# Attention, routed experts and a gated MLP on one core: the last stage's spatial products ordered by halves of the tokens, its output rows right behind them, its weights split beside the first batch

### What is the reference?

```python
def _moe2_ref(x, w_in, g_ln, w_sg, b_sg, w_out):
    h = x @ w_in
    h = 0.5 * h * (1.0 + np.tanh(c * (h + 0.044715 * h ** 3)))
    u, v = (h[..., :d_ff // 2], h[..., d_ff // 2:])
    v_n = (v - mu) / np.sqrt(var + 1e-06) * g_ln
    v_s = np.einsum('ts,bsd->btd', w_sg, v_n) + b_sg[None, :, None]
    gated = u * v_s
    return (x + gated @ w_out).astype(np.float32)
```

### Which lines change?

The spatial products, and the gating behind them, go through all four feature tiles of the first 288 tokens and then of the rest. Output rows 0 and 1 wait for the four gated pieces of the first half alone and follow the spatial products directly; the transposes of the next batch are put between the rows. The weights have a buffer of their own (`w_raw`) and are split in nine pieces during the first batch. The first batch of `y` is loaded tile by tile, with a semaphore each, and scaled and split alternately. A GELU on one column is placed at the stage's start. Results are stored in three parts (rows 0 and 1, rows 2 and 3, the tail). The batch loop is written out, and `prob` is read without a copy.

```diff
+    def mix(i):
+        half, c = divmod(i, DC)
+        return c, half, slice(HALF * half, HALF * half + HALF)
+    def halves_for(t):
+        return DC if P * t + rows(t) <= HALF else 2 * DC
+    STORES = ((0, 2), (2, FULL), (FULL, QT))
...
     @block.sync
-        load(0, 0)
-        for n, (raw, parts, cols, at) in enumerate(staged):
-            sp.dma_start(raw, io["dense"][:, at:at + cols.stop - cols.start]).then_inc(w_raw[n], 16)
+        for t in range(QT):
+            r = rows(t)
+            sp.dma_start(y[0][0:r, t, :], batch_rows(io["y_rows"], 0, P * t, r)).then_inc(first_loaded[t], 16)
+        sp.dma_start(w_raw[:, AT_SG:], io["dense"][:, IN_COLS + AT_SG:DENSE]).then_inc(raw_loaded[0], 16)
+        sp.dma_start(w_raw[:, 0:AT_SG], io["dense"][:, IN_COLS:IN_COLS + AT_SG]).then_inc(raw_loaded[1], 16)
...
     @block.scalar
-        y_high(0)
-        for n, (raw, parts, cols, at) in enumerate(staged):
-            act.wait_ge(w_raw[n], 16)
-            nc.scalar.copy(parts[0][:, cols], raw).then_inc(w_high_done, 1)
+        nc.scalar.activation(warm[:], ident[:, 0:1], ACT.Gelu_apprx_tanh)
+        for t in range(QT):
+            y_high(0, t)
...
-                    if n == 0:
-                        act.wait_ge(w_split, 1)
                     nc.scalar.activation(v[0:r, n, :], bank[0:r, 0:G], ACT.Gelu_apprx_tanh).then_inc(a_out, 1)
...
+                if b == 0 and 2 <= n < 2 + QT:
+                    w_high(n - 2)
+                if b == 0 and n >= A_ITEMS - DC:
+                    w_high(n - A_ITEMS + DC + QT)
...
     @block.vector
+        for t in range(QT):
+            r = rows(t)
+            dve.wait_ge(first_loaded[t], 16)
+            nc.vector.tensor_scalar(y[0][0:r, t, :], y[0][0:r, t, :], prob[0:r, t:t + 1], None, ALU.mult).then_inc(y_scaled, 1)
+            if t > 0:
+                y_low(0, t - 1)
+        y_low(0, QT - 1)
...
-                if t > 1:
-                    v_low(b, t - 2)
+                if b == 0 and t > 0:
+                    w_low(t - 1)
             normalise(b, QT - 1)
...
+            add_row(b, 0)
+            add_row(b, 1)
+            if b + 1 < B:
+                y_low(b + 1, 0)
+                y_low(b + 1, 1)
+            add_row(b, 2)
+            if b + 1 < B:
+                y_low(b + 1, 2)
+                y_low(b + 1, 3)
+            add_row(b, 3)
+            if b + 1 < B:
+                y_low(b + 1, 4)
+            add_row(b, 4)
     @block.tensor
+        def row(b, t):
+            r = rows(t)
+            pe.wait_ge(gated_split, V_ITEMS * b + halves_for(t))
+            if QT * b + t >= 2:
+                pe.wait_ge(row_out, QT * b + t - (1 if t >= 2 else 0) if t >= 2 else QT * b)
+            for c in range(DC):
+                last = product(ps_r[0:r, t % 2, :], lambda p: gated_parts[p][:, c, P * t:P * t + r],
+                               lambda p: w_out[p][:, c, :], c == 0, c == DC - 1)
+            last.then_inc(row_done, 1)
...
+            row(b, 0)
+            row(b, 1)
+            if b + 1 < B:
+                turn_y(b + 1, 0)
+                turn_y(b + 1, 1)
+            row(b, 2)
+            if b + 1 < B:
+                turn_y(b + 1, 2)
+                turn_y(b + 1, 3)
+            row(b, 3)
+            if b + 1 < B:
+                turn_y(b + 1, 4)
+            row(b, 4)
```

More of the change, by code:

```diff
@@ L1204, in gmlp @@
     exponent = sb("exponent", [P, 1])
-    prob_b = sb("prob_b", [P, QT])
+    warm = sb("warm", [P, 1])
     ident, prob = route["ident"], route["prob"]
     w_in = [dense[part][:].rearrange("p (c f) -> p c f", c=DC) for part in ("high", "low")]
+    w_raw = sb("w_raw", [P, DENSE - IN_COLS])
     w_out_parts = [sb(f"w_out_{part}", [P, DC * D], F32R) for part in ("high", "low")]
@@ L1212, in gmlp @@
     g_ln, b_sg = sb("g_ln", [P, DC]), sb("b_sg", [P, S])
-    bias_loaded = sem("bias_loaded")
     ps_a = psum("ps_a", [P, 2, 512])
@@ L1216, in gmlp @@
     ps_r = psum("ps_r", [P, 2, 512])
+    first_loaded = [sem(f"first_loaded{t}") for t in range(QT)]
     y_loaded = [sem("y_loaded0"), sem("y_loaded1")]
+    raw_loaded, bias_loaded = [sem("raw_loaded0"), sem("raw_loaded1")], sem("bias_loaded")
+    w_high_done, w_split = sem("w_high_done"), sem("w_split")
     y_done, y_high_done = sem("y_done"), sem("y_high_done")
-    y_scaled, const_set, prob_copied = sem("y_scaled"), sem("const_set"), sem("prob_copied")
+    y_scaled, const_set = sem("y_scaled"), sem("const_set")
     a_done, a_out, y_split = sem("a_done"), sem("a_out"), sem("y_split")
@@ L1226, in gmlp @@
         sem("mixed"), sem("biased"), sem("gated"), sem("gated_high_done"), sem("gated_split"))
-    row_done, row_out, stored = sem("row_done"), sem("row_out"), sem("stored")
-    passed = sem("passed_g")
+    row_done, row_out, stored = sem("row_done"), sem("row_out"), [sem("stored0"), sem("stored1")]
     block = ctx.enter_context(nc.Block(no_gpsimd_drain=True))
[L1232 to L1237, removed]
@@ L1238, in gmlp @@
-    w_raw, w_high_done, w_split = [sem(f"w_raw{n}") for n in range(len(staged))], sem("w_high_done"), sem("w_split")
+    AT_SG = DC * D
     A_ITEMS = QT + 2 * DC
     V_ITEMS = 2 * DC
[L1242 to L1248, removed]
+    W_PIECES = [(w_sg_parts, slice(n * S, n * S + S), AT_SG + n * S) for n in range(QT)] + [
+        (w_out_parts, slice(n * D, n * D + D), n * D) for n in range(DC)]
@@ L1250, in y_bank @@
     def y_bank(t):
         return ps_a[:, t % 2, :] if t % 4 < 2 else ps_v[:, t % 2, :]
+    def mix(i):
[3 more added lines that the diff above has]
+        return DC if P * t + rows(t) <= HALF else 2 * DC
     def batch_rows(dram, b, at, n):
-        return dram[b * S + at:b * S + at + n, :] if isinstance(b, int) else dram[bass.ds(b * S + at, n), :]
+        return dram[b * S + at:b * S + at + n, :]
+    STORES = ((0, 2), (2, FULL), (FULL, QT))
@@ L1257, in _, with load @@
     @block.sync
     def _(sp):
-        def load(b, par):
+        def load(b):
+            par = b % 2
             sp.dma_start(y[par][:, 0:FULL, :], batch_rows(io["y_rows"], b, 0, FULL * P).rearrange("(t p) d -> p t d", p=P)).then_inc(y_loaded[par], 16)
             sp.dma_start(y[par][0:TAIL, FULL, :], batch_rows(io["y_rows"], b, FULL * P, TAIL)).then_inc(y_loaded[par], 16)
[L1263 to L1272, removed]
@@ L1277, in _ @@
         sp.dma_start(g_ln[:], io["g_ln"]).then_inc(bias_loaded, 16)
         sp.dma_start(b_sg[:], io["b_sg"].to_broadcast([P, S])).then_inc(bias_loaded, 16)
-        load(1, 1)
-        batches(sp, body)
+        load(1)
+        for b in range(B):
+            par = b % 2
+            for first, end in STORES:
+                sp.wait_ge(row_out, QT * b + end)
+                if end <= FULL:
+                    sp.dma_start(batch_rows(io["out"], b, P * first, P * (end - first)).rearrange("(t p) d -> p t d", p=P),
+                                 y[par][:, first:end, :]).then_inc(stored[par], 16)
+                else:
+                    sp.dma_start(batch_rows(io["out"], b, FULL * P, TAIL), y[par][0:TAIL, FULL, :]).then_inc(stored[par], 16)
+            if b + 2 < B:
+                sp.wait_ge(stored[par], 16 * len(STORES))
+                load(b + 2)
@@ L1282, in _ @@
+        for par in range(2):
+            sp.wait_ge(stored[par], 16 * len(STORES) * B // 2)
     @block.gpsimd
@@ L1285, in _, with scale @@
         pool.wait_ge(const_set, 1)
-        def body(b, par, k, last):
+        def scale(b):
+            par = b % 2
             pool.wait_ge(y_scaled, QT * b)
[L1290 to L1296, removed]
+            pool.wait_ge(y_loaded[par], 32 * ((b - 2) // 2 + 1 if par == 0 else b // 2 + 1))
+            for t in range(QT):
                 r = rows(t)
-                nc.gpsimd.tensor_scalar(y[par][0:r, t, :], y[par][0:r, t, :], prob_b[0:r, t:t + 1], None, ALU.mult).then_inc(y_scaled, 1)
+                nc.gpsimd.tensor_scalar(y[par][0:r, t, :], y[par][0:r, t, :], prob[0:r, QT * b + t:QT * b + t + 1], None, ALU.mult).then_inc(y_scaled, 1)
+        for b in range(B):
             for t in range(QT):
@@ L1302, in body, with y_high, w_high @@
                 nc.gpsimd.tensor_tensor(rstd[0:r, t:t + 1], var_eps[0:r, t:t + 1], exponent[0:r], ALU.pow).then_inc(rstd_done, 1)
-        batches(pool, body)
+            if b + 1 < B:
+                scale(b + 1)
     @block.scalar
     def _(act):
[L1308 to L1312, removed]
-        y_high(0)
-        for n, (raw, parts, cols, at) in enumerate(staged):
-            act.wait_ge(w_raw[n], 16)
-            nc.scalar.copy(parts[0][:, cols], raw).then_inc(w_high_done, 1)
-        def body(b, par, k, last):
+        def y_high(b, t):
+            r = rows(t)
+            act.wait_ge(y_done, QT * b + t + 1)
+            nc.scalar.copy(y_t[0][:, :, P * t:P * t + r], y_bank(t)[:, 0:DC * r].rearrange("p (c q) -> p c q", q=r)).then_inc(y_high_done, 1)
+        def w_high(n):
+            parts, cols, at = W_PIECES[n]
```

(178 more changed lines are left out.)

### What did one profiled run look like?

One profiled execution on the slowest core, in us unless ns is written; L12 is line 12 of the kernel. 1 busy time (PEld: TensorE's weight loads), 2 busy tenths in 40 slices (PEclk: granted clock), 3 DMA queues, 4 the chain that ended last, 5 costly groups with the idle time before them and its releaser, 6 DMA issues. The chain is left out here.

```text
span 992.1 us, 17262 instructions
## 1 busy us (share of the span) xinstructions
PE 909.2 (92%) x5956; PEld 708.0 (71%) x5956; DVE 674.9 (68%) x1299; ACT 564.2 (57%) x900; POOL 226.2 (23%) x218
## 2 busy tenths in 40 slices
PE   5999999999999960799999999999859999999996
PEld 2666766666676650688888888888649888797894
DVE  6888587777868522699999799999454435444252
ACT  4776466666656611699899799899443122132220
POOL 1312044133113213222222233222104013040000
PEclk9999899999999975799999999999979999999998
DMA  5223122322420640513545356301050020110101
GB/s 131 79 57 96 55 55 56 114 55 52 129 59 27 104 175 1 212 44 132 199 141 205 122 202 224 117 30 39 1 209 1 1 96 1 55 42 1 48 1 48
DMA packets 44220, 84.75 MB, mean 85 GB/s; under 512 B 8492, under 2 KB 17068, under 8 KB 43888
## 3 DMA queue, kind: packets, MB, share of 16 engines
q1 hardware_dynamic: 37408, 71.95, 23.6%
q0 software_dynamic: 5584, 9.74, 3.0%
q10 hardware_dynamic: 1152, 2.10, 0.7%
HBM read 71.34 MB, written 16.09 MB: 88 GB/s over the span
## 5 line engine op out<-in xcount | busy, mean ns | idle before, releaser
L439 ACT COPY probs_t<-ps_ring 128x512 f32<-128x512 f32 (+1 forms) x192 | 104.4, 560 | 86.7 <-PE ps_ring L494 58.5
L600 DVE TENSOR_REDUCE max_tau<-ps_s 128x1 f32<-128x576 f32 x144 | 107.7, 748 | 50.4 <-PE ps_s L471 46.6
L1067 DVE TENSOR_TENSOR up_low<-w,up_high 128x1024 fp32r<-128x1024 f32 x100 | 118.9, 1224 | 33.5 <-ACT up_high L977 29.9
L1071 DVE TENSOR_TENSOR down_low<-w,down_high 128x1024 fp32r<-128x1024 f32 x100 | 117.9, 1219 | 8.5 <-ACT down_high L999 7.5
L390 ACT ACTIVATE w<-ps_s,max_tau 128x576 f32<-128x576 f32 x144 | 107.5, 746 | 26.9 <-DVE max_tau L600 26.5
L977 ACT CAST up_high<-w 128x1024 fp32r x100 | 103.5, 1054 | 33.5 <-issue 18.4
L999 ACT CAST down_high<-w 128x1024 fp32r x100 | 104.8, 1056 | 19.6 <-PE ps_y L1127 19.6
L525 PE MATMUL ps_ring<-probs_t,v_pair 128*64 128x144 f32 x1280 | 95.3, 298 | 0.9 <-ACT probs_t L439 0.9
L525 PEld LDWEIGHTS ps_ring<-probs_t,v_pair 128*64 128x64 f32 x1280 | 78.5, 141 | 11.8 <-issue 10.2
L1125 PE MATMUL ps_h<-up_high,x_slot_t_high 128*128 128x512 f32 x200 | 82.1, 410 | 2.6 <-DVE x_slot_t_low L1075 2.6
L1125 PE MATMUL ps_y<-down_high,hidden_t_high 128*128 128x512 f32 x200 | 82.7, 413 | 1.3 <-ACT y_slot L1011 1.3
(11 more groups left out here) (207 smaller groups left out, 2048.8 us busy)
## 6 DMA issues: line engine op xcount, KB each, us to landing
w<-in_w SPq DMA_DIRECT2D x16, 2048.0 KB, 9.1
w<-in_q SPq DMA_DIRECT2D x32, 288.0 KB, 4.5
v_pair<-in_v SPq DMA_DIRECT2D x16, 256.0 KB, 2.8
x_rows_dram<-w SPq DMA_DIRECT2D x4, 1024.0 KB, 4.4
y<-y_rows_dram SPq DMA_DIRECT2D x4, 1024.0 KB, 5.5
out<-y SPq DMA_DIRECT2D x4, 1024.0 KB, 4.2
w<-in_k SPq DMA_DIRECT2D x8, 432.0 KB, 5.1
k_buf<-in_k SPq DMA_DIRECT2D x8, 432.0 KB, 5.1
```

The lines of the kernel that those rows point to most:

```text
L439: nc.scalar.copy(out, src).then_inc(evacuated, 1)
L600: nc.vector.tensor_reduce(max_tau[:, n % 4, 0:1], scores(n), AX_XY, ALU.max, negate=True).then_inc(maxed, 1)
L1067: nc.vector.tensor_tensor(up_parts[1][j][:], raw_up(e, j), up_parts[0][j][:].bitcast(F32), ALU.subtract).then_inc(up_low, 1)
L1071: nc.vector.tensor_tensor(down_parts[1][j][:], raw_down(e, j), down_parts[0][j][:].bitcast(F32), ALU.subtract).then_inc(down_low, 1)
```

### How fast was the old version?

| what | value |
|---|---|
| time, median of 3 (lowest, highest) | 992.05 us (987.75, 996.72) |
| the profiled execution: its time, its span | 993.73 us, 992.1 us |
| busy share: PE, DVE, ACT, POOL | 92%, 68%, 57%, 23% |
| granted TensorE clock, mean | 0.957 |
| first load of `y` issued | 720.89 us |
| loads of 256 KB (`v_pair`), median from issue to landing | 2.8 us |
| stores `out<-y`, 1024 KB, median from issue to landing | 4.2 us |

### What did the forecast say?

TensorE was taken to hold the last stage's chain of waits almost alone; only its idle time could go. Savings of 1.2 + 1.6 + 3.3 + 2.3 + 1.6 + 2.0 = 12.0 us gave 980.0 us, range 975.5 to 985.5.

### Faster or slower?

New time over old: 0.9893, so faster.

The changed kernel took 981.34 us (median of 8, 976.41 to 987.24) beside 993.0 us (median of 8, 985.66 to 996.72) for the kernel before: a ratio of 0.9893, 95% interval 0.9852 to 0.9934. The profiled execution took 981.77 us, with a span of 980.1 us; its last stage began at 720.81, before the change at 720.89, so the two spans can be compared directly. What follows measures from there, the issue of the first load of `y`, since that point itself moved from 714.5 to 722.9 us among the executions of this study, in work that the change does not touch.

What follows compares the result with a forecast made beforehand.

Steps and rivals of the forecast that it cites:

- The end: Ahead of the first output row: 2.30 us idle time goes, and 1.6 us from eight products at 0.43 instead of 0.23 us.
- Between batches: Between batches: rows 0 and 1 cover the waits for the last gated half and a bank, 3 x 1.1 = 3.3 us.
- The store behind the last addition: After the last addition: about 5.1 us with 1.2 MB; a tail of 128 KB should need about 3, saving 2 us.
- The stall ahead of the first GELU: Before the product at 740.20: 1.62 us, spent on weight splits and a table load, goes in full.
- The earlier start: Stage start: loads per tile bring the first product at about 731 instead of 732.51; clock may rise no earlier; 1.2 us.
- The feared way to end slower: Last stage: VectorE's queue costs about 4 us in three batches, half clock another 4: 996 us; slower by over 1% 0.03.

### Why was the prediction right?

The forecast was 980.0 us, within 975.5 to 985.5, 12.0 us below the kernel before; measured were 981.34 us, 11.7 us below it, and in the two traces 11.9 us. The main cause of the outcome is that TensorE, which carries the chain of waits through the last stage, lost its idle time there, and with it products at half clock: that is 9.6 of the 11.9 us by which the stage shrank (271.2 to 259.3 us), with the same matmuls in it. The other 2.3 us are the shorter store at the end. Mechanism and total were right. That the sum came out within 0.1 us of the traces is luck: it had 1.0 us too much for the start, and 0.5 and 0.3 us too little for the batches and the store, and the interval of the measured ratio allows anything from 6.6 to 14.7 us.

- **The end: 3.9 us forecast, 3.95 measured.** Forecast were 2.3 us of waiting ahead of the first output row, since that row waited for all gated pieces, and 1.6 us of slow products behind the wait. From the last spatial product to the last addition the time fell from 18.9 to 14.95 us. With the order by halves undone it was 18.9 again.
- **Between batches: 3.3 us forecast, 3.8 measured** (62.72 to 61.46 us for a batch, three times). The forecast named two waits, for the last gated half and for a bank. The trace before has one wait of TensorE there, 1.21 us, for the bank, which a split of the transposed tile releases; that split stood directly behind the last gated piece in VectorE's queue. With the five transposes in one block again and the halves kept, 1.12 us of it came back in every batch. But the halves are needed too: with rows directly behind the products and no halves, TensorE waited 2.3 us in every batch, the clock fell behind three of the four waits, and the kernel took 995.63 us, no faster than before the change. The two parts work only together, because each of them exposes a wait that the other covers.
- **The store behind the last addition: 2.0 us forecast, 2.3 measured** (5.10 to 2.78 us). With one store put back it was 5.03.
- **The stall ahead of the first GELU: 1.62 us forecast and gone.** The load of the GELU's table, 1.28 us in the chain ahead of it, now runs while `y` is loaded. The Trainium skill, ScalarE: Activation LUTs, section "What ACT_TABLE_LOAD costs", gives about 1283 ns for the load itself; the trace agrees. The splitting of the weights ahead of it moved as well, and no run took the two apart.
- **The earlier start: 1.2 us forecast, 0.2 measured in the trace** (1.86 us up to the first spatial product, less 1.62). This is the term that was mis-sized. The first product came 1.8 us earlier, as forecast, and the prediction allowed for a clock that rises no earlier. It rose 2 us later, so eleven products instead of two started at half clock, which cost 1.8 us. Scaling and splitting by turns had left gaps of 0.9 us between the transposes. The size depends on the trace: in four further kernels with this same start the term comes to 0.2 to 1.1 us. With TensorE kept busy by added transposes the clock was full before the first product, and the first spatial product came 1.6 to 2.5 us earlier than in these five traces. With the batch loaded whole, TensorE began 4 us later without gaps, and the first spatial product was no later (37.4 against 37.6 to 38.5 us, one trace against five). So the load tile by tile brought nothing that these traces can show.

The feared way to end slower, TensorE held up by VectorE's longer queue of additions and splits, did not occur: no wait of TensorE is left between the batches. Its other half, a clock that stays low through the first input products, did occur, at 1.8 us and not 4.

What stays open: why the clock rises after 2.7 us of dense transposes in one trace and after 5.0 in another, and how much of the gain from added work at the start is due to filled gaps and how much to beginning earlier.

### What carries over to other kernels?

When the engine that sets the time waits at the end of a tile for its last result to pass through two other engines, order the tile so that the next consumer needs only its first half, and put independent work where the next wait would appear. Check which wait ends last: here the order by halves alone gained nothing between batches, because the wait for a bank was still there. And count what a wait costs from start to start of the work around it: one with 0.40 us in its bracket cost 0.65. An earlier start of a clock-gated engine is worth only what it does at the full clock: if its work arrives in drips, try starting it later and dense, or filling the gaps (each helped or did no harm here in one trace). And judge a change in one stage by that stage's own time in the trace: the whole kernel scattered by about 11 us, and one variant with a stage 3 us longer had the shorter total.

### What did the runs show of the hardware?

- The granted clock fell around idle times of TensorE of 2.3 us, once within the wait and otherwise 0.3 to 1.5 us behind it, and not every time. With the same wait in four batches it cost 0, 2.9, 1.7 and 1.6 us. Behind seven idle times of 1.1 to 1.6 us, in the kernel before and in the one with the transposes in one block, it stayed full.
- From the start of TensorE's work to the full clock it took 2.7, 5.0 and 5.7 us when the work had few gaps or none, and 9.9 to 11.2 us in five traces where four tiles of transposes came in pairs with gaps of 0.8 to 1.2 us. Transposes alone were enough: with the first batch loaded whole, and with added transposes, the clock was full before the first product.
- A store of 128 KB landed in 2.3 us, one of 512 KB in 2.7 and one of 1024 KB in 4.2. The 128 KB issued 0.4 us behind the 1024 KB took 4.1.
